# Turned q and k from the host, stacks written in place, a min with a two-step exponential bias, an eighth low weight slot

### Which function is being tuned?

```python
# 1. attention over equal buckets: B=2, H=8, S=768, D=64, proj (64, 6)
q_bits, k_bits = (q @ proj > 0), (k @ proj > 0)          # 6 bits each
mask   = bucket(q_bits)[..., :, None] == bucket(k_bits)[..., None, :]
scores = where(mask, q @ k.T / sqrt(D), -1e9)
attn   = exp(scores - rowmax(scores))                    # a row with no match is uniform
x      = (attn / (attn.sum(-1) + 1e-9)) @ v              # -> (1536, 512)
# 2. soft mixture: phi (512, 32), 8 experts of 4 slots, w1 (512, 1024), w2 (1024, 512)
d, c   = softmax(x @ phi, axis=0), softmax(x @ phi, axis=1)
x      = c @ stack([relu((d.T @ x)[e] @ w1[e]) @ w2[e] for e in range(8)])
# 3. h = x @ w_in (512, 2048); out = (h * sigmoid(1.702 * h)) @ w_out (2048, 512)
```

### What was edited?

`kernel()` now passes arrays that are rearranged on the host: q and k turned to (64, 768) and stored twice, one under the other (128 rows), v with a row per partition, and one array of constants. The kernel no longer transposes q and k, no longer sums v, and no longer copies stacks by DMA. GpSimd writes the parts straight into the stacks (head 0 and part of head 1: ScalarE and VectorE too); the bits are scaled by GpSimd in a step of its own and still placed by DMA, those of head 0 by ScalarE. The scores have the other sign, so VectorE reduces the minimum; a row without a match gets scale 0 and bias 0 in the exponential, for which VectorE has two small steps after the reduction where there was one. The uniform part of such rows, which GpSimd added, is gone. The number of low slots is 8 (before 7), 12 in all.

```diff
-        LO = 7
+        LO = 8
...
 @block.sync
-            def place_high(n, r):
-                sp.wait_ge(split_high, n + 1)
-                for dst, to, rows in ((stack_a1, q_rows, q_rows), (stack_b1, q_rows, k_rows),
-                                      (stack_a1, k_rows, q_rows), (stack_b2, q_rows, k_rows)):
-                    sp.dma_start(dst[r][to, :].bitcast(F32), high[rows, :].bitcast(F32)).then_inc(high_in[r], DMA)
-            def place_low(n, r, src):
...
+            sp.dma_start(const[:, :], consts).then_inc(consts_in, DMA)
+            sp.dma_start(both[:, 0, :], qk_dram[0]).then_inc(qk_in[0], DMA)
+            load_qk(1, 1, both_second)
...
             def body(m, r, k):
+                if within(m, 2) and (not isinstance(m, int) or m > 0):
+                    sp.wait_ge(hash_ready, m + 2)
+                    sp.wait_ge(k_again, m + 2)
+                    load_qk(m + 2, r, both)
                 if within(m, 1):
                     place_bits(m + 1, 1 - r)
-                    place_low(m + 1, 1 - r, low)
...
+                if isinstance(m, int) and m == 0:
                     fill(sp, 6)
+                elif isinstance(m, int) and m == HEADS - 3:
+                    fill(sp, 7)
 @block.gpsimd
+            def scale_bits(n):
+                pool.wait_ge(k_low, n + 1)
+                pool.wait_ge(hash_taken, n + 1)
+                nc.gpsimd.tensor_tensor(bits[:, :], bits[:, :], bit_times.broadcast_to([P, HC]), ALU.mult)\
+                    .then_inc(bits_scaled, 1)
             def body(m, r, k):
                 if within(m, 1):
-                    split_low_of(m + 1)
-                if within(m, -1):
-                    finish(m - 1, 1 - r, k + r - 1)
-                if within(m, 1):
-                    fold_v(m + 1, 1 - r, k + r)
+                    scale_bits(m + 1)
                 if within(m, 2):
-                    split_high_of(m + 2, r, k + r + 1)
+                    pool.wait_ge(qk_in[r], (k + 2) * 2 * DMA)
+                    pool.wait_ge(scores_ready, m * TILES + TILES)
+                    nc.gpsimd.tensor_tensor(stack_a1[r][:, :], both[:, 0, :], over(q_scale, slice(0, P)), ALU.mult)\
+                        .then_inc(q_high, 1)
+                    high_k(r, both)
+                    low_q(m + 2, r, both)
+                    low_k(m + 2, r, both)
+                    nc.gpsimd.tensor_tensor(stack_b2[r][lower, :], both[lower, 1, :], over(k_scale, lower), ALU.mult)\
+                        .then_inc(k_again, 1)
 @block.tensor
-                    if p == TILES - 2 and within(m, 2):
-                        turn_qk(m + 2, r, k + 1, nat)
...
-                    if p == TILES - 1:
-                        sum_v(m, r)
 @block.vector
-                nc.vector.tensor_reduce(max_raw[:, r, p:p + 1], s_ps[p % 2], axis=AX.XY, op=ALU.max)\
-                nc.vector.tensor_scalar(neg_max[:, r, p:p + 1], max_raw[:, r, p:p + 1], MASKED, -SCALE,
-                                        ALU.max, ALU.mult).then_inc(max_ready, 1)
+                nc.vector.tensor_reduce(low, s_ps[p % 2], axis=AX.XY, op=ALU.min).then_inc(min_found, 1)
+                dve.wait_ge(min_found, g + 1)
+                nc.vector.tensor_scalar(exp_scale[:, r, p:p + 1], low, EMPTY, -1.0, ALU.is_lt, ALU.mult)\
+                    .then_inc(scale_found, 1)
+                dve.wait_ge(scale_found, g + 1)
+                nc.vector.tensor_scalar(exp_bias[:, r, p:p + 1], low, exp_scale[:, r, p:p + 1], -1.0, ALU.mult, ALU.mult)\
+                    .then_inc(min_ready, 1)
```

More of the change, by code:

```diff
@@ L32, with kernel_program @@
 BIG = 2.0 ** 40
-MASKED = -8e9
+EMPTY = 1e9
 DMA = 16
-def kernel_program(nc, q, k, v, proj, phi, w1, w2, w_in, w_out, out):
-    B, H, S, D = q.shape
-    NB = proj.shape[1]
+def kernel_program(nc, qk, v, consts, phi, w1, w2, w_in, w_out, out):
+    B, H, _, _, S = qk.shape
+    D = v.shape[3] // (S // 128)
     HD = H * D
@@ L198, in kernel_program @@
         hash_ps = ps[:, 7, 0:HC]
[L199 to L206, removed]
+        ones_set = sem("ones_set")
+        consts_in = sem("consts_in")
         phi_in = sem("phi_in")
         qk_in = [sem(f"qk_in{r}") for r in range(2)]
[L209 to L212, removed]
-        v_in = [sem(f"v_in{r}") for r in range(2)]
[L214 to L218, removed]
+        q_high = sem("q_high")
+        q_low = sem("q_low")
+        k_high = sem("k_high")
+        k_low = sem("k_low")
+        k_again = sem("k_again")
+        v_in = [sem(f"v_in{r}") for r in range(2)]
         hash_ready = sem("hash_ready")
         hash_taken = sem("hash_taken")
+        bits_scaled = sem("bits_scaled")
+        first_bits = sem("first_bits")
         bits_in = [sem(f"bits_in{r}") for r in range(2)]
@@ L417, in _, with load_qk, load_v @@
         def _(sp):
[L418 to L421, removed]
+            def load_qk(n, r, dst):
+                for w in range(2):
+                    sp.dma_start(dst[:, w, :], qk_dram[bass.ds(n * 2 + w, 1), :, :].rearrange("a p s -> p (a s)"))\
                         .then_inc(qk_in[r], DMA)
-            def load_v(m, r):
+            def load_v(n, r):
                 sp.dma_start(nat_v[:, r, :, :].rearrange("p t d -> p (t d)"),
-                             v_dram[bass.ds(m, 1), :, :].rearrange("a (p t) d -> p (a t d)", p=P))\
-                    .then_inc(v_in[r], DMA)
+                             v_dram[bass.ds(n, 1), :, :].rearrange("a p n -> p (a n)")).then_inc(v_in[r], DMA)
             def place_bits(n, r):
-                sp.wait_ge(hash_taken, n + 1)
+                sp.wait_ge(bits_scaled, n)
                 for j in range(NQ):
@@ L481, in body @@
                     fill_half(1 - r, k + r - 1)
[L482 to L488, removed]
+                if isinstance(m, int) and m == 0:
                     fill(sp, 6)
+                elif isinstance(m, int) and m == HEADS - 3:
+                    fill(sp, 7)
+                elif isinstance(m, int) and m == HEADS - 2:
                     sp.wait_ge(scores_ready, (HEADS - 1) * TILES)
-                    sp.wait_ge(high_in[1], PAIRS * 4 * DMA)
-                    sp.wait_ge(low_in[1], PAIRS * 2 * DMA)
-                    fill(sp, 7)
+                    fill(sp, 8)
                 elif isinstance(m, int) and m == HEADS - 1:
@@ L498, in body @@
                     sp.wait_ge(t_ready[1], HEADS * TILES - 1)
-                    fill(sp, 8)
+                    fill(sp, 9)
             heads(sp, body)
@@ L521, in _ @@
         def _(pool):
[L522 to L541, removed]
@@ L542, in _ @@
-            rows_k = ((QUAD, 0.0, 0.0), (3 * NB, -1.0, 1.0), (2 * NB, 0.0, 1.0), (NB, 0.0, 1.0))
-            for steps in zip(rows_q, rows_k):
-                pool.wait_ge(consts_set, done)
-                for j in range(NQ):
-                    count, *values = steps[j % 2]
-                    for c, value in enumerate(values):
-                        last = nc.gpsimd.memset(hash_c[j * QUAD:j * QUAD + count, c:c + 1], value)
-                last.then_inc(consts_set, 1)
-                done += 1
@@ L551, in _ @@
-            pool.wait_ge(consts_set, done)
-            pool.sem_inc(x_done, K0)
-            pool.sem_inc(consts_ready, 1)
-            def split_high_of(n, r, k):
-                for b in range(2):
-                    pool.wait_ge(qk_taken[b], n + 1)
-                pool.wait_ge(high_in[1 - r], k * 4 * DMA)
-                nc.gpsimd.tensor_tensor(high[:, :], qk, ones[:, 0:1].broadcast_to([P, S]), ALU.mult)\
-                    .then_inc(split_high, 1)
-            def split_low_of(n):
-                pool.wait_ge(hash_ready, n + 1)
-                pool.wait_ge(split_high, n + 1)
-                nc.gpsimd.tensor_tensor(low[:, :], qk, high[:, :], ALU.subtract).then_inc(split_low, 1)
@@ L593, in _, with low_q @@
-            fold_v(0, 0, 0)
-            split_high_of(1, 1, 1)
+            nc.gpsimd.memset(ones[:, :], 1.0).then_inc(ones_set, 1)
+            lower, upper = slice(0, D), slice(D, P)
+            over = lambda column, rows: column[rows, :].broadcast_to([D if rows != slice(0, P) else P, S])
+            def low_q(n, r, src):
+                pool.wait_ge(q_high, n + 1)
+                nc.gpsimd.tensor_tensor(stack_a2[r][lower, :], src[lower, 0, :], stack_a1[r][lower, :], ALU.subtract)\
+                    .then_inc(q_low, 1)
@@ new lines, in high_k, with low_k @@
+            def high_k(r, src):
+                nc.gpsimd.tensor_tensor(stack_b1[r][:, :], src[:, 1, :], over(k_scale, slice(0, P)), ALU.mult)\
+                    .then_inc(k_high, 1)
+            def low_k(n, r, src):
+                pool.wait_ge(k_high, n + 1)
+                nc.gpsimd.tensor_tensor(stack_b1[r][upper, :], src[upper, 1, :], stack_b1[r][upper, :], ALU.subtract)\
+                    .then_inc(k_low, 1)
+            def scale_bits(n):
[3 more added lines that the diff above has]
+                    .then_inc(bits_scaled, 1)
@@ L596, in body @@
```

(194 more changed lines are left out.)

159 lines of the change are left out of this document (46 added, 113 removed).

### Where does the old version spend its time?

The page is one execution under the profiler, slowest core; times in us unless marked ns, Lnnn a source line. Parts: engine busy times, 40 slices in busy tenths (PEclk is TensorE's granted clock), DMA queues, the critical chain, the costliest instruction groups (busy, mean ns, idle before and its releaser), DMA issues.

```text
span 480.3 us, 8550 instructions
## 1 busy us (share of the span) xinstructions
PE 460.0 (96%) x2939; PEld 341.5 (71%) x2939; DVE 304.0 (63%) x582; ACT 226.8 (47%) x476; POOL 108.7 (23%) x194
## 2 busy tenths in 40 slices
PE   7789999999999999999999999689999999999997
PEld 6577678776687766777675754236788888888885
DVE  3377778777787777877763440105999486648661
ACT  1376667866678666786664331115633221121110
POOL 4234344443444434444311000000000000000000
PEclk9799999999999999999999999999999999999999
DMA  5547768767776677773685659997000110010002
GB/s 139 142 114 206 185 190 234 193 206 197 197 213 196 202 192 203 214 199 106 195 294 186 253 202 373 396 409 285 1 0 2 44 45 0 2 72 16 1 0 87
DMA packets 55833, 76.76 MB, mean 160 GB/s; under 512 B 29313, under 2 KB 33281, under 8 KB 55297
## 3 DMA queue, kind: packets, MB, share of 16 engines
q1 hardware_dynamic: 55808, 76.44, 51.4%
HBM read 51.45 MB, written 3.15 MB: 114 GB/s over the span
## 4 chain that ended last, share of the span: by engine, by line
PE 88%; DMA 7%; DVE 2%; SPq 1%; ACT 1%; issue 1%; ACTq 0%; DVEq 0%
PE ps L653 16%; PE ps L673 13%; PE ps L663 12%; PE ps L912 9%; PE ps L914 9%; PE ps L913 9%; DMA ring_lo<-in_moe_w 4%; PE ps L637 3%; PE ps L629 2%; PE ps L892 2%; PE ps L816 2%; PE ps L622 2%; PE ps L835 2%; PE ps L742 1%; PE ps L683 1%; DMA arena<-in_k 1%
## 5 line engine op out<-in xcount | busy, mean ns | idle before, releaser
L1046 DVE TENSOR_REDUCE max_raw<-ps 128x1 f32<-128x768 f32 x96 | 91.9, 957 | 49.5 <-PE ps L653 48.5
L653 PE MATMUL ps<-stack_b,stack_a 96*128 96x384 f32 (+1 forms) x384 | 93.5, 366 | 4.7 <-ACT arena L933 1.6
L933 ACT ACTIVATE arena<-ps,neg_max 128x768 f32<-128x768 f32 x96 | 86.8, 904 | 17.4 <-DVE neg_max L1049 16.0
L927 ACT COPY arena<-ps 128x384 f32<-128x384 f32 x144 | 64.4, 482 | 51.1 <-PE ps L663 51.0
L653 PEld LDWEIGHTS ps<-stack_b,stack_a 96*128 96x128 f32 (+1 forms) x384 | 63.5, 192 | 28.9 <-ACT arena L933 14.9
L663 PE MATMUL ps<-ident,arena 128*128 128x128 f32 x576 | 79.8, 274 | 1.1 <-ACT arena L927 1.0
L912 PE MATMUL ps<-w_high,g_high 128*128 128x512 f32 x192 | 75.0, 390 | 1.2 <-DVE g_low L1227 1.1
L914 PE MATMUL ps<-w_high,g_low 128*128 128x512 f32 x192 | 74.7, 389 | 0.0
L913 PE MATMUL ps<-w_low,g_high 128*128 128x512 f32 x192 | 74.7, 389 | 0.0
L663 PEld LDWEIGHTS ps<-ident,arena 128*128 128x128 f32 x576 | 68.9, 141 | 5.0 <-ACT arena L933 1.4
L673 PE MATMUL ps<-arena 128*64 128x384 f32 x384 | 68.0, 491 | 0.0
(11 more groups left out here) (121 smaller groups left out, 463.6 us busy)
## 6 DMA issues: line engine op xcount, KB each, us to landing
ring_lo<-in_moe_w SPq DMA_DIRECT2D x12, 1024.0 KB, 5.5
ring_lo<-in_moe_w SPq DMA_DIRECT2D x6, 2048.0 KB, 16.7
stack_a<-high SPq DMA_DIRECT2D x32, 192.0 KB, 3.1
stack_b<-high SPq DMA_DIRECT2D x32, 192.0 KB, 3.3
arena<-in_moe_w SPq DMA_DIRECT2D x3, 2048.0 KB, 8.4
arena<-in_q SPq DMA_DIRECT2D x16, 192.0 KB, 3.2
arena<-in_k SPq DMA_DIRECT2D x16, 192.0 KB, 3.4
arena<-in_v SPq DMA_DIRECT2D x16, 192.0 KB, 2.4
```

Source lines behind the costliest of these rows:

```text
L653: last = nc.tensor.matmul(s_ps[p % 2][:, c, :], a[r][0:used, rows], b[r][0:used, cols], start=(a is stack_a1), stop=(a is stack_a2))
L927: nc.scalar.copy(probs_t[:, place(r, p), b * HALF:(b + 1) * HALF, :], ring[b].rearrange("p (a s) -> p a s", a=HALF)).then_inc(t_taken[b], 1)
L933: nc.scalar.activation(probs[:, p % 2, :].rearrange("p (c s) -> p c s", c=2), s_ps[p % 2], ACT.Exp, bias=neg_max[:, r, p:p + 1], scale=SCA ...
L1046: nc.vector.tensor_reduce(max_raw[:, r, p:p + 1], s_ps[p % 2], axis=AX.XY, op=ALU.max)\
```

### How fast was the old version?

| what | value |
|---|---|
| time, median of 3 runs (range) | 479.94 us (479.64 to 482.36) |
| profiled execution: its own time, its span | 482.05 us, 480.3 us |
| granted TensorE clock, mean of the span | 0.989 |
| busy: PE, PEld, DVE, ACT, POOL | 460.0, 341.5, 304.0, 226.8, 108.7 us |
| 14 to 40 us (26 us): PE, DVE, ACT busy; clock | 21.9, 16.1, 14.2 us; 0.87 |
| 40 to 265 us (225 us): PE, DVE, ACT, POOL busy | 223.4, 166.5, 153.9, 92.0 us |
| 295 to 355 us (60 us): PE busy; DMA share | 53.0 us; 0.66 |
| POOL `high` 128x768, `low` 128x768, mean of one | 1.47, 1.82 us |
| DMA while the experts run | about 400 GB/s |

### Faster or slower?

The kernel now needs 1.1% less time.

The changed kernel took 475.59 us (median of 4 runs, 475.25 to 475.85) against 480.93 us for the kernel before, measured beside it (479.64 to 482.36): ratio 0.9885, 95% interval 0.9845 to 0.9925. The profiled execution has a span of 473.4 us (its own time was 475.25 us), the one before 480.3 us (482.05 us). The four runs of the changed kernel had 0.996 to 1.000. These are the page's lines of the changed kernel: the busy shares, the chain that ended last by line, and the costliest groups (busy us, mean ns of one | idle before, releaser).

The account below looks back on a forecast made before the run. The prediction took the loop as bound by TensorE, busy all the time but only just, with the score buffer's round about as long. Sum: 479.9 - 9.5 (start) - 4.5 (experts) + 4 (loop) = 470 us, range 462.5 to 477.5.

Parts of the forecast that it names:

- the three terms: Start, -9.5 us; experts, -4.5 us; loop, +4 us; rounds and small steps elsewhere were put at 0.
- The start: Before the loop: stacks written in place bring first scores at about 9.5 us, head 1's at about 20: -9.5 us.
- The experts: Expert weight stream: one more slot means one 2 MB fill fewer, 5 us at 400 GB/s: -4.5 us.
- The loop: Over 14 heads: removed transposes and the second bias step cancel or worse, 0.1 to 0.5 us a head longer, +4 us.
- GpSimd: In the loop: stack steps and bits' scaling, nearly 9 us a head, then bit transfers; under a microsecond of slack.
- the named way to a slower kernel: In the loop: GpSimd and the bits set the period, 16 us a head or more, giving back 17 us or more; 484 us.

### Why was the prediction right, and where it was not?

**The main cause.** The kernel became faster because weights for the experts arrive earlier and the first heads start earlier, and it became only 1.1% faster because the loop got slower. The net gain is no larger than what the eighth slot gives: with seven slots again the rest of the change took 480.91 us, and the kernel before, run beside it, 479.64 us (ratio 1.0014, interval 0.9993 to 1.0035), while with eight slots the changed kernel took 475.59 us for 480.93 before. So the rest of the change nets nothing. Its parts cancel: the start gained 7.2 us by the traces, some 2 of them through the clock of the profiled execution (an estimate, below), and the loop lost 5.7 us. The cause of that loss is the second small VectorE step behind the minimum together with the exponential's scale read per partition: with one step and a constant scale the kernel took 462.95 us, 12.6 us less, of which 10.2 us lie in the loop.

**Faster by about 10 us, predicted 470.** Measured 475.6, inside the range of 462.5 to 477.5, towards its upper end. The direction and the three terms held; each was off in size. By the traces the terms are -7.2, -5.7 and +5.7 us where -9.5, -4.5 and +4 were predicted, and the span fell by 6.9 us. The miss at the experts made up for a part of the other two, which is luck. The medians differ by 5.3 us only, since the profiled execution of the kernel before (482.05 us) was slower than its median and that of the changed kernel (475.25 us) a little faster.

**The start: predicted -9.5 us, measured -7.2.** The first scores came at 11.6 us and not at 9.5, the next head's at 22.5 us (before 29.6) and not at about 20. The 9.5 us was out of reach: ScalarE writes the first head's hash bits into the stacks in four steps of 0.61 us, one behind the other, and the last of them ends at 10.6 us. The other 1.0 us is TensorE's own order, in which the second head's hashes, begun only at 9.8 us, and eight filler matmuls stand ahead of the first scores. In the traces of the five other kernels with this start the first scores came at 10.3 to 10.9 us, so that part changes from run to run. How much the order alone costs was not tried. The gain itself, no copy to wait for, was read from the traces and not tested by a run of its own, and it holds the 2 us or so by which a lower clock had delayed the profiled kernel before (0.87 from 14 to 40 us, against 1.00 in the changed kernel's trace; the scores, transposes and hashes of one tile took 4.34 us at half the clock and 2.26 us at the full one). In four other traces with the changed start the clock fell as well, between 15 and 21 us; there the first scores had come 0.7 to 1.3 us earlier, and the first head's product with v was copied at 34.1 to 34.6 us, as in the trace without such a fall (34.3 us).

**The experts: predicted -4.5 us, measured -5.7.** That one transfer of 2 MB fewer removes TensorE's one wait was right; with seven slots the stretch took 72.56 us instead of 67.38. The term was undersized because it took the wait alone. Behind the wait the granted clock was 0.59 over the next 32 matmuls, which took 3.22 us where they take 1.86 us at full clock. The wait of the matmuls, 4.2 us, and these 1.4 us make up the 5.7 us to 0.1; with seven slots again 3.6 and 1.6 us make up the 5.2 us in the same way. That 5.2 us is also what 2 MB take at 400 GB/s is chance: no wait for weights is left with the eighth slot, so the gain is what TensorE had lost, and not what the stream saved.

**The loop: predicted 0.1 to 0.5 us a head, +4 us, measured 0.36 us a head and +5.7 us.** The prediction held that TensorE, busy nearly all the time, would not gain by losing six transposes, since the round of a score buffer (scores, reduction, small step, exponential, then scores again) is as long as its work. In the changed kernel this is so: put back as filler the transposes cost 0.2 us a head, not their 0.82 us. It is not so for any round: with one small step and a constant scale a head took 14.64 us, 0.34 us less than before the change, so with the round at its old length the rest of the change, TensorE's smaller work included, gave something, and the longer round took 0.70 us back. The round was put at 3.25 us before and 0.18 us more after; the first round measured 3.22 us and 3.57 us. The term was half of what it is, since the second step starts only when the first has written (0.15 us, a gap of 0.04, then 0.21 us with its operand read per partition, where one step of 0.15 us stood), and since the exponential's own 0.09 us was missed. The scale read per partition costs the kernel 1.4 us of span, the second step the rest, 0.61 us a head. The per-head range just held what came; the sum took its middle.

The Trainium skill, "ScalarE: Activation LUTs", section "What ACT_TABLE_LOAD costs", gives about 93 ns for each [128,1] operand that an ACTIVATE reads per partition. The trace agrees: 992 ns with scale and bias read so, 902 and 904 ns with the bias alone.

**GpSimd: predicted to leave under a microsecond of slack, and named as part of the loss.** This step failed, so a part of the +4 us had the wrong reason. With GpSimd's five steps cut to a twelfth a head took 15.35 us, as before the cut. The argument added up the steps, the load of q and k and the four bit transfers to a time just short of the next head's scores; in the trace TensorE waits in the loop for the exponential and for nothing of this list, and the named way to a slower kernel, 16 us a head, did not come about.

### What carries over to other kernels?

When two buffers alternate between engines, write down the round of one buffer and compare it with the work of each engine per two tiles. Where the round is as long or longer, work taken from a busy engine gives little (here 0.2 us for 0.82 us of work), and each step added to the round is paid in every round, here 0.61 us a head of six tiles for a step of 0.25 us with its hand-over. A statistic that goes from a reduction into an activation should get there in one small step, with constants where they suffice; a rare case (a row without a match) that is treated in the round is paid for by every tile.

Where a stream of transfers runs without pause ahead of a stage, one buffer more that is filled in an earlier, less loaded stage takes one transfer out of it. What that is worth is read from the stage: the wait that goes away, and the slow work behind the wait, here 3.6 and 1.6 us. And before two traces are compared, compare their granted clocks: the kernel before took 478.0 to 482.1 us, as wide a span as a term of the prediction's sum.
